# Moving the token routing behind the first expert's activations and a weight-remainder quarter from GpSimd to VectorE

**Trace summary.** The page is one execution under the profiler, slowest core; times in us unless marked ns, Lnnn a source line. Parts: engine busy times, 40 slices in busy tenths (PEclk is TensorE's granted clock), DMA queues, the critical chain, the costliest instruction groups (busy, mean ns, idle before and its releaser), DMA issues.

```text
span 327.6 us, 6584 instructions
## 1 busy us (share of the span) xinstructions
PE 312.1 (95%) x2376; PEld 281.4 (86%) x2378; DVE 211.1 (64%) x490; ACT 196.4 (60%) x375; POOL 188.5 (58%) x170
## 2 busy tenths in 40 slices
PE   7799999989999999999999999999999999999991
PEld 3588888868889999999999999888999999999991
DVE  6856777796865656474645555798986666655610
ACT  2377786786576666766766767466465544543520
POOL 5985688861698988979897969601031111111221
PEclk9999999999999999999999999999999999999998
DMA  8999999971498939484757576000010000000010
GB/s 141 152 253 226 214 196 288 292 277 45 143 374 266 346 119 330 137 304 162 263 196 237 200 237 238 3 0 2 2 48 1 25 24 26 24 25 26 24 47 29
DMA packets 61650, 48.68 MB, mean 149 GB/s; under 512 B 42544, under 2 KB 57008, under 8 KB 61616
## 3 DMA queue, kind: packets, MB, share of 16 engines
q1 hardware_dynamic: 57856, 43.28, 46.5%
q0 software_dynamic: 1920, 4.73, 4.1%
q10 hardware_dynamic: 1840, 0.21, 0.9%
HBM read 38.37 MB, written 9.85 MB: 147 GB/s over the span
## 4 chain that ended last, share of the span: by engine, by line
PE 73%; DVE 8%; ACT 6%; issue 5%; POOL 3%; DMA 3%; SPq 0%; DVEq 0%; POOLq 0%; ACTq 0%
PE ps L1389 23%; PE ps L1674 15%; PE ps L1657 15%; PE ps L1390 11%; ACT scores L778 4%; PE ps L1683 3%; PE ps L1383 1%; DVE own L1036 1%; DMA wsq<-in_w_dram 1%; PE ps L1525 1%; DVE place L994 1%; DMA rows_in<-x_slots 1%; ACT yt L791 1%; DMA x_slots<-w_raw,slot 1%; POOL own_place L577 1%
## 5 line engine op out<-in xcount | busy, mean ns | idle before, releaser
L522 POOL TENSOR_TENSOR w_lo<-w_raw,w_hi 128x768 fp32r<-128x768 f32 x33 | 60.3, 1852 | 11.2 <-DVE w_lo L528 9.9
L1389 PE MATMUL ps<-xe,w_hi 128*128 128x448 f32 x192 | 61.9, 378 | 1.1 <-POOL w_lo L522 0.7
L1389 PE MATMUL ps<-h,w_hi 128*128 128x448 f32 x192 | 61.8, 377 | 0.6 <-ACT h L745 0.6
L1674 PE MATMUL ps<-w_hi,h 128*128 128x384 f32 x192 | 51.4, 339 | 0.0
L1390 PE MATMUL ps<-h,w_lo 128*128 128x224 f32 x192 | 50.8, 265 | 0.0
L1390 PE MATMUL ps<-xe,w_lo 128*128 128x224 f32 x192 | 50.8, 264 | 0.0
L684 POOL TENSOR_TENSOR rstd<-var_b,minus_half 128x1 f32<-128x1 f32 x12 | 6.8, 566 | 71.3 <-DVE var_b L1335 71.3
L1657 PE MATMUL ps<-w_hi,xe 128*128 128x512 f32 x144 | 46.4, 392 | 0.2 <-DVE xe L1227 0.2
L969 DVE TENSOR_TENSOR ps<-ps,rk_in 128x448 f32<-128x448 f32 x32 | 20.2, 632 | 32.8 <-ACT rk_in L738 32.8
L1389 PEld LDWEIGHTS ps<-xe,w_hi 128*128 128x128 f32 x192 | 36.0, 187 | 5.8 <-issue 3.1
L1389 PEld LDWEIGHTS ps<-h,w_hi 128*128 128x128 f32 x192 | 36.0, 188 | 3.6 <-ACT h L745 0.9
(11 more groups left out here) (166 smaller groups left out, 619.1 us busy)
## 6 DMA issues: line engine op xcount, KB each, us to landing
w_raw<-in_moe_w_dram SPq DMA_DIRECT2D x15, 1536.0 KB, 7.7
x_slots<-zeros SPq DMA_DIRECT2D x8, 336.0 KB, 4.4
rk_in<-in_r_dram SPq DMA_DIRECT2D x12, 192.0 KB, 4.8
rk_in<-in_k_dram SPq DMA_DIRECT2D x12, 192.0 KB, 5.4
v_in<-in_v_dram SPq DMA_DIRECT2D x12, 192.0 KB, 4.8
out_dram<-zeros SPq DMA_DIRECT2D x1, 2304.0 KB, 8.2
w_raw<-in_moe_w_dram SPq DMA_DIRECT2D x3, 512.0 KB, 5.9
rows_in<-x_slots SPq DMA_DIRECT2D x8, 192.0 KB, 8.2
```

Of the source, the lines that this page charges most:

```text
L522: eng.tensor_tensor(w1_lo[:, :, cols], w1_raw[:, i, :, cols], w1_hi[:, :, cols].bitcast(F32), ALU.subtract).then_inc(g.w1_lo, 1)
L1389: pe.matmul(ps[:, bank, 0:2 * n], w_hi, x[:, c, 0:2 * n], start=first, stop=False, skip_group_check=True)
L1674: last = pe.matmul(ps[:, OB + i, 0:DM], ht[:, f, i * P:(i + 1) * P], wt[:, f, :], start=(f == 0 and z == 0), stop=(f == KF - 1 and z == 2))
```

**Starting point.**

| | before |
|---|---|
| median of 3 runs | 329.41 us (329.4 to 330.86) |
| profiled execution: time / span | 329.46 us / 327.6 us |
| granted TensorE clock, mean | 0.995 of full |
| PE busy | 312.1 us (95%) |
| PEld busy | 281.4 us (86%) |
| DVE busy | 211.1 us (64%) |
| ACT busy | 196.4 us (60%) |
| POOL busy | 188.5 us (58%) |
| chain that ended last | PE 73%, DVE 8%, ACT 6%, issue 5%, POOL 3%, DMA 3% |

**Task.**

```python
for t in range(S):                       # attention, B=2, H=8, S=768, D=48
    cur = einsum('bhd,bhe->bhde', u[None] * kt, vt)
    y[:, :, t] = einsum('bhd,bhde->bhe', rt, state + cur)
    state = w[None, :, :, None] * state + einsum('bhd,bhe->bhde', kt, vt)

logits = x @ w_gate                      # experts: x is y as (1536, 384)
expert_idx = argmax(logits, axis=1)
gate_w = softmax(logits)[arange(N), expert_idx]
# token i goes to row counts[e] of expert e, while counts[e] < capacity
h = maximum(einsum('ecd,edf->ecf', disp, w1), 0.0)
y = einsum('ecf,efd->ecd', h, w2)
out[i] = gate_w[i] * y[expert_idx[i], pos[i]]

h = x @ w_in                             # the last layer
solu = h * softmax(h)
ln = (solu - mu) / sqrt(var + 1e-06) * g_ln
out = ln @ w_out
```

**Modification.** Four edits. VectorE makes all four quarters of the first w1's remainder: the first no longer between the last tile's masks but after the last tile's choice of experts, the others in one run behind the remainder of the first rows. `below_max` of the last tile stands ahead of them. The routing, apart from its first instruction (`kept`), becomes a function that is called after the first expert's activations. GpSimd loses the fourth quarter; its waits for the routing's result move to the second expert, and it scatters no token of the metadata during the first expert. On TensorE the second late tile and the last count stand ahead of the matmuls that place the first expert's loaded rows.

```diff
--- before.py
+++ after.py
@@ -644,10 +644,6 @@
                         in_=token[:, t, :], in_offset=None, bounds_check=last_row,
                         oob_is_err=False).then_inc(meta_written, 16)
 
-            pool.wait_ge(sorted_ready, 1)
-            pool.wait_ge(token_ready, 2)
-            pool.wait_ge(meta_cleared, 16)
-            lo_w1(pool, 0, 0, usual, parts=[3])
             told = 0
             for e in range(E):
                 pool.wait_ge(usual.w2_lo, e + 1)
@@ -655,7 +651,11 @@
                     lo_w1(pool, e, e % 2, usual, parts=[2, 3])
                 for d in range(1, KD):
                     lo_w2(pool, e, e % 2, usual, d)
-                more = min(told + (1 if e == 0 else 2), NT)
+                if e == 1:
+                    pool.wait_ge(sorted_ready, 1)
+                    pool.wait_ge(token_ready, 2)
+                    pool.wait_ge(meta_cleared, 16)
+                more = min(told + (0 if e == 0 else 2), NT)
                 tell_tokens(range(told, more))
                 told = more
                 lo_w1(pool, e + 1, (e + 1) % 2, usual, parts=[0, 1])
@@ -1044,8 +1044,6 @@
 
             def mask_scores(t):
                 for a in range(2):
-                    if t == NT - 1 and a == 1:
-                        lo_w1(dve, 0, 0, usual, parts=[0])
                     if t == 0 and a == 1:
                         dve.wait_ge(first_odd_ready, 1)
                     else:
@@ -1185,49 +1183,53 @@
             late_columns(1)
             take_logits(NT - 1)
             pick_experts(len(GROUPS) - 1)
+            lo_w1(dve, 0, 0, usual, parts=[0])
             rank_late(2)
             late_columns(2)
             late_slots()
             add_picked(len(GROUPS) - 1)
+            below_max(NT - 1)
             dve_first_xe_lo(dve)
-            lo_w1(dve, 0, 0, usual, parts=[1, 2])
-            below_max(NT - 1)
+            lo_w1(dve, 0, 0, usual, parts=[1, 2, 3])
 
             dve.wait_ge(total_done, 1)
             dve.tensor_scalar(kept[:], ps[:, UB, TOT], float(CAP), None, ALU.min).then_inc(route_ready, 1)
-            dve.wait_ge(route_ready, 1)
-            dve.tensor_reduce(most[:], kept[0:1, :], AX_X, ALU.max).then_inc(most_ready, 1)
-            dve.wait_ge(most_ready, 1)
-            dve.tensor_scalar(overflow[:], most[:], float(N1), None, ALU.is_gt).then_inc(overflow_ready, 1)
-
-
-            dve.wait_ge(before_ready, 2)
-            dve.tensor_tensor(chosen[:], top[:].unsqueeze(2).to_broadcast([P, NT, E]),
-                              desc[:].unsqueeze(1).to_broadcast([P, NT, E]), ALU.is_equal).then_inc(route_ready, 1)
-            dve.tensor_tensor(firsts[:], before[:], kept[:].unsqueeze(1).to_broadcast([P, E, E]), ALU.mult)\
-                .then_inc(route_ready, 1)
-            dve.tensor_scalar(place_b[:], rank[:], float(CAP), BIG, ALU.is_ge, ALU.mult).then_inc(route_ready, 1)
-            dve.wait_ge(route_ready, 3)
-            dve.tensor_reduce(first[:], firsts[:], AX_X, ALU.add).then_inc(route_ready, 1)
-            dve.wait_ge(exp_ready, len(GROUPS))
-            dve.tensor_reduce(expsum[:], lexp[:], AX_X, ALU.add).then_inc(expsum_ready, 1)
-            dve.wait_ge(expsum_ready, 1)
-            dve.tensor_scalar(token[:].bitcast(F32)[:, :, 1], expsum[:], 1e-9, None, ALU.add).then_inc(token_ready, 1)
-            dve.wait_ge(route_ready, 5)
-            dve.tensor_copy(offs[:], first[0:1, :]).then_inc(offs_ready, 1)
-            dve.tensor_tensor(chosen_first[:], chosen[:], first[:].unsqueeze(1).to_broadcast([P, NT, E]), ALU.mult)\
-                .then_inc(route_ready, 1)
-            dve.wait_ge(route_ready, 6)
-            dve.tensor_reduce(place_a[:], chosen_first[:], AX_X, ALU.add).then_inc(route_ready, 1)
-            dve.tensor_tensor(place_c[:], place_b[:], rank[:], ALU.add).then_inc(route_ready, 1)
-            dve.wait_ge(route_ready, 8)
-            dve.tensor_tensor(sorted_to[:], place_a[:], place_c[:], ALU.add).then_inc(sorted_ready, 1)
+
+            def route():
+
+                dve.wait_ge(route_ready, 1)
+                dve.tensor_reduce(most[:], kept[0:1, :], AX_X, ALU.max).then_inc(most_ready, 1)
+                dve.wait_ge(most_ready, 1)
+                dve.tensor_scalar(overflow[:], most[:], float(N1), None, ALU.is_gt).then_inc(overflow_ready, 1)
+
+
+                dve.wait_ge(before_ready, 2)
+                dve.tensor_tensor(chosen[:], top[:].unsqueeze(2).to_broadcast([P, NT, E]),
+                                  desc[:].unsqueeze(1).to_broadcast([P, NT, E]), ALU.is_equal).then_inc(route_ready, 1)
+                dve.tensor_tensor(firsts[:], before[:], kept[:].unsqueeze(1).to_broadcast([P, E, E]), ALU.mult)\
+                    .then_inc(route_ready, 1)
+                dve.tensor_scalar(place_b[:], rank[:], float(CAP), BIG, ALU.is_ge, ALU.mult).then_inc(route_ready, 1)
+                dve.wait_ge(route_ready, 3)
+                dve.tensor_reduce(first[:], firsts[:], AX_X, ALU.add).then_inc(route_ready, 1)
+                dve.wait_ge(exp_ready, len(GROUPS))
+                dve.tensor_reduce(expsum[:], lexp[:], AX_X, ALU.add).then_inc(expsum_ready, 1)
+                dve.wait_ge(expsum_ready, 1)
+                dve.tensor_scalar(token[:].bitcast(F32)[:, :, 1], expsum[:], 1e-9, None, ALU.add).then_inc(token_ready, 1)
+                dve.wait_ge(route_ready, 5)
+                dve.tensor_copy(offs[:], first[0:1, :]).then_inc(offs_ready, 1)
+                dve.tensor_tensor(chosen_first[:], chosen[:], first[:].unsqueeze(1).to_broadcast([P, NT, E]), ALU.mult)\
+                    .then_inc(route_ready, 1)
+                dve.wait_ge(route_ready, 6)
+                dve.tensor_reduce(place_a[:], chosen_first[:], AX_X, ALU.add).then_inc(route_ready, 1)
+                dve.tensor_tensor(place_c[:], place_b[:], rank[:], ALU.add).then_inc(route_ready, 1)
+                dve.wait_ge(route_ready, 8)
+                dve.tensor_tensor(sorted_to[:], place_a[:], place_c[:], ALU.add).then_inc(sorted_ready, 1)
+                dve.wait_ge(offs_ready, 1)
 
             def first_m_lo(signal):
                 dve.tensor_tensor(xe_lo[:, 0:2, 0:P], yT[:, 0:2, 0:P], xe_hi[:, 0:2, 0:P].bitcast(F32), ALU.subtract)\
                     .then_inc(signal, 1)
 
-            dve.wait_ge(offs_ready, 1)
             for e in range(E):
                 if e == 0:
                     dve_h_sum(dve, e, usual, [0])
@@ -1241,6 +1243,8 @@
                 dve_h_lo(dve, e, usual, [1])
                 dve_h_sum(dve, e, usual, [3])
                 dve_h_lo(dve, e, usual, [2, 3])
+                if e == 0:
+                    route()
                 if e < E - 1:
                     dve_xe_lo(dve, e + 1, usual)
                 else:
@@ -1618,9 +1622,9 @@
             count_before(len(GROUPS) - 2)
             split_x(NT - 1)
             place_late(0, range(2, KD))
+            place_late(1)
+            count_before(len(GROUPS) - 1)
             place_first_rows()
-            count_before(len(GROUPS) - 1)
-            place_late(1)
             place_late(2)
             pe.wait_ge(sum_ready, len(GROUPS))
             pe.wait_ge(late_rank, len(LATE))
```

**Forecast.** TensorE, busy 95%, was taken as the bound, with gain only in the handover from attention to the first expert: 329.4 - 0.85 (mask) - 1.25 (first expert) = 327.3, plus 0.1 for small waits: 327.4 us, range 326.7 to 328.5.

**After the run.** The kernel needs nearly the same time, 0.37% less.

The kernel after takes 328.48 us (median of 22 runs, 327.96 to 330.5) beside 329.69 us (22 runs, 329.28 to 331.36) of the kernel before: ratio 0.9963, 95% interval 0.995 to 0.9977. It is 1.2 us faster, a gain clear of the noise but of less than 0.5%. The profiled execution took 328.48 us with a span of 326.7 us (before 329.46 and 327.6); TensorE is busy 95% as before, VectorE 216.2 us (66%) for 211.1.

A forecast was written before the change was run, and what follows sets the result against it.

The forecast's parts named there:

- the term for the first expert: VectorE before the first sum of activations: one quarter (0.95 us) replaces 2.2 us of routing, 1.25 us sooner.
- the case that it held likeliest: Whole kernel: the change makes it faster, chance 0.68, against 0.27 for within 0.5% and 0.05 for slower.
- The mask: Last attention tile: with w1's quarter out from between the masks, the second mask and everything behind come about 0.85 us sooner.
- a cover for the quarter's new place: Quarter moved to VectorE's wait for the last tile's counts: nothing charged, since the count, now ahead of the rows, comes sooner.
- fills that hole almost exactly: After the first expert's activations: the routing fits VectorE's idle 2.04 us ahead of the next expert's rows.
- The way against the forecast: Second expert: routing delays VectorE's w2 remainder, GpSimd's third and fourth w1 quarters; with late loads over 2.1 us lost, 330.5 us.

**Why the prediction was right, and where it was wrong.**

The prediction said 327.4 us, 2.0 us below the 329.4 us that it started from, in a range of 326.7 to 328.5. The kernel took 328.48 us, 1.2 us below the 329.69 us of the kernel before. It is right in direction and inside the range by 0.02 us, but the case that it held likeliest, a gain of over 0.5%, did not come. That the time still fell inside is partly luck: the term for the first expert was lost again, and what TensorE's new order gave, for which the prediction had no term, made up for a part of it.

**The main cause of the outcome.** Two parts of the change, the first quarter of w1's remainder out from between the masks and TensorE's new order, are the whole gain: applied to the kernel before without the rest they gave 328.39 us (ratio to before 0.9964), the whole change 328.48 us (0.9963). The move of the routing and of the fourth quarter brought TensorE's restart in the first down product another 1.28 us forward, to 88.53 us, and then lost it, because in its new place the routing ran beside GpSimd's subtractions and took 5.7 us for 2.2. TensorE waited 0.99 us for the remainder of the second expert's rows, which VectorE makes behind the routing, and 0.37 us for GpSimd's next quarters. With one edit more, GpSimd held until the routing was done, the routing took 2.4 us, both waits went, the last matmul came 2.53 us sooner than before in place of 1.32, and the kernel took 327.5 us (0.9933).

**The mask.** The prediction took 0.85 us off the wait of 1.10 us for the last mask. The wait fell to 0.27 us, so that size is right, but not its way to the end. With the quarter moved alone, TensorE then waited 0.71 us for the first expert's rows from DRAM, where it had waited 0.25, and the first expert started 0.50 us sooner; so did the last matmul, and the median did not show it (329.51 us, ratio 1.0, 0.9985 to 1.0014). With TensorE's order changed too, as in the change, the first expert started 1.31 us sooner. The prediction gave the order no term of its own; it had it only as a cover for the quarter's new place.

**VectorE's chain in the first expert.** The prediction replaced 2.2 us of routing by 0.95 us of quarter: with the mask 2.1 us. The first sum came 2.66 us sooner, the restart of TensorE 2.66 us. From the first rows' remainder to the first sum VectorE gained 1.35 us (5.09 us before, 3.74 after), so this term was right; the rest of the surplus are the 1.31 us for 0.85 ahead of it. With the routing put back ahead of the activations and the fourth quarter still on VectorE the kernel took 329.25 us (ratio 0.9984), and the last matmul came only 0.46 us sooner than before.

**The step that failed** is the sentence that the routing "fills that hole almost exactly". By it the routing would follow the activations in the 2.04 us in which VectorE stood idle before the second expert's rows, and cost nothing. The hole of 2.04 us was measured and so were the 2.2 us, but the 2.2 us were measured while GpSimd issued a DMA or waited. In its new place the routing met GpSimd's subtractions, which ran without a break from 86.66 to 95.04 us. Instructions of VectorE with two inputs in SBUF, and the `tensor_scalar` of 12 elements, waited there until GpSimd's current instruction ended: 1.85 and 1.83 us beside instructions of 1.83 us, 1.02 and 1.00 us when these were cut in half, 0.21 and 0.16 us without them. Reductions (0.20 to 0.25 us) and the sums with an input in PSUM (0.61 to 0.63 us) kept their durations, and so did a `tensor_scalar` of a single element (0.14 us). The Trainium skill states most of this rule: its page "SBUF — State Buffer", section "Who interferes with whom", says that VectorE and GpSimd share a port pair as an exclusive lock that is held for a whole instruction, that a VectorE instruction with two SBUF inputs contends with GpSimd's reads, and that a reduction never does. The traces agree in each of these three points, by the durations just given; the `tensor_scalar` of 12 elements reads one tensor, so the three points do not cover it, and only the traces tell that it was held. The profile of before hinted at it as well: VectorE's third of w2's remainder takes 1.22 us where GpSimd waits for it, and 2.13 us where GpSimd works (95.23 to 98.92):

```profile
88.02 1.22 DVE L528 TENSOR_TENSOR w_lo<-w_raw,w_hi 128x1024 fp32r<-128x1024 f32 x1
...
97.88 2.13 DVE L528 TENSOR_TENSOR w_lo<-w_raw,w_hi 128x1024 fp32r<-128x1024 f32 x1
```

**The way against the forecast** that the prediction named was that a late routing pushes back VectorE's third of w2 and with it GpSimd's quarters. This is what happened, at 0.37 us. With the routing one place further back, behind the remainder of the second expert's rows, TensorE waited 1.76 us for GpSimd's quarter and the kernel took 330.1 us (0.9998); seven of its twelve executions took 330.04 us and more, five 328.87 to 329.31.

**What evened out.** The same hold shows at the change to the last layer. The remainder of its first rows, two SBUF inputs on VectorE, takes 1.37 us before, 0.47 after and 2.01 in the kernel in which GpSimd waits for the routing, according to where GpSimd is in its last quarters. In this order:

```profile
208.84 1.37 DVE L1227 TENSOR_TENSOR xe<-place,xe 128x256 fp32r<-128x256 f32 x1 [0.48 <-ACT xe L860]
```

```profile
207.36 0.47 DVE L1230 TENSOR_TENSOR xe<-place,xe 128x256 fp32r<-128x256 f32 x1 [0.48 <-ACT xe L860]
```

```profile
205.69 2.01 DVE L1230 TENSOR_TENSOR xe<-place,xe 128x256 fp32r<-128x256 f32 x1 [0.48 <-ACT xe L860]
```

Each of the three ends 0.2 to 0.3 us behind the end of one of GpSimd's quarters; this is read from the traces, and no run was made for it alone. Before, TensorE waited 0.20 us for it, and after the change not at all. TensorE's lead over the kernel before, 1.09 us at the second expert's down product, was 1.65 us at the last layer's first matmul and 1.32 at the last one. Where those 0.33 us went is open.

**What to carry to other kernels.**

Before an instruction of VectorE is moved into a hole, look at what GpSimd does in that hole: a small instruction with two inputs in SBUF can cost there what is left of the GpSimd instruction beside it, however little it computes (here 1.85 us for 0.21). If such a sequence must stand on the path, let GpSimd wait for it if it has slack (here its next two quarters came 1.65 us later, and that cost nothing), or shorten its instructions (cut in half, they brought the routing from 5.7 to 5.0 us). And try the steps of a change alone and together, and read marks in the traces beside the medians: here two steps that brought the last matmul 0.5 us forward each, which neither median showed, brought it 1.27 us forward as a pair, because TensorE met two waits in a row, for the mask and for the loaded rows, and each step shortened one.

**What the runs showed of the hardware that was not expected.**

A wait can cost TensorE more than its length. In the trace of the kernel with the routing one place further back it stood idle for 1.76 us; behind that the granted clock was 0.57 to 0.58 for some 4 us and its matmuls took 0.60 us each in place of 0.38, about 1.6 us more (the lag behind the kernel after grew from 0.18 to 1.77 us). This is one traced execution, and five of the twelve of that kernel took over 1 us less, at a higher mean clock. In the two traces at 328.1 and 328.5 us of the kernel after the waits of 0.98 to 0.99 and 0.37 us were followed by matmuls of 0.38 us at clock 1.00. The Trainium skill's page "TensorE: Matmul & The Clock Gate" tells, in its section "What's actually happening" and the table behind it, of a clock gate that can pass half of the pulses, which makes 1.2 GHz; the matmuls of 0.60 us agree with the lower level, 1.2 GHz.

The same drop comes in some executions of an unchanged kernel. Two executions of the kernel after, at 16 to 20 us, early in the attention, as the window, its length, TensorE's busy time with its number of matmuls, granted clock, DMA share and GB/s; first the one of 328.48 us, then one of 329.35 us:

```profile
16.00:20.00 4.00, 4.00 (x66) 1.00 1.19 236
```

```profile
16.00:20.00 4.00, 4.00 (x41) 0.57 1.12 242
```

In the 3 us before, TensorE had been idle over half the time in both (1.33 and 1.40 us busy), so its idle time does not tell the two apart; what does is open. The 22 times behind the kernel's 328.48 us go with their mean clock: of 16 executions with 0.992 to 0.997 fifteen take 327.96 to 328.82 us (one takes 330.5), and the six with 0.988 to 0.991 take 329.08 to 329.77 us. A change of 1 us in this kernel is as large as that, so its medians need many runs and its traces need the marks.
